# Last products: sums of block 1 ahead of block 2's operands, other load order, weight pairs in other weights, distances loaded apart

### Which function is being tuned?

```python
def _moe2_ref(x, w_gate, w_val, w_out):          # x: 2304 x 512, w_gate and w_val: 512 x 1536
    gate = 1.0 / (1.0 + np.exp(-(x @ w_gate)))
    val = x @ w_val
    return (gate * val @ w_out).astype(np.float32)   # w_out: 1536 x 512
# before it, the position bias: psi_rel = log1p(abs(i - j)), psi_i = log1p(max(i, 1)),
# h = relu(psi_rel / psi_i * w1 + b1), bias = h @ w2
```

### What does the change do?

The distances are loaded first and by themselves, then the hidden weights, then the rows; the loads of attention wait for the distances. The pairs of `w_out` go with weights 1, 2, 4, 6, 8 and 10 instead of 2 to 7, and `load_b(0)` is issued in the last weight instead of two weights before, behind `load_b(2)`. In the last products, `load_sum(4)` is issued behind the loads of block 2, and for block 1 alone the sums and the copy stand ahead of block 2's operands.

```diff
     def sync_start(self, sp):
+        S = self.S
+        sp.dma_start(self.dist, self.logs[:, 0:S]).then_inc(self.log_loaded, 16)
         sp.dma_start(self.hid[:], self.hidden).then_inc(self.hid_loaded, 16)
-        sp.dma_start(self.log[:], self.logs).then_inc(self.log_loaded, 16)
+        sp.dma_start(self.log[:, S:], self.logs[:, S:]).then_inc(self.rows_loaded, 16)
...
         nc.vector.tensor_scalar(self.u[:], self.dist, self.hid[:, 1:2], None, ALU.mult).then_inc(self.u_done, 1)
+        dve.wait_ge(self.rows_loaded, 16)
...
         made.sync_start(sp)
+        sp.wait_ge(made.log_loaded, 16)
         given.load_qk(sp, 0)
...
-    TSTEPS = range(2, 2 + PAIRS)
-    assert TSTEPS.stop < up2.N - 2
+    TSTEPS = (1, 2, 4, 6, 8, 10)
+    assert len(TSTEPS) == PAIRS and TSTEPS[-1] < up2.N - 1
...
-            if i == 2:
-
-                sp.wait_ge(acts.lo_done[3], 12)
             if i - 1 in TSTEPS:
-                last2.store_pair(sp, i - 1 - TSTEPS.start)
+                last2.store_pair(sp, TSTEPS.index(i - 1))
             if i in TSTEPS:
-                last2.load_pair(sp, i - TSTEPS.start)
-            if i == TSTEPS.stop + 1:
+                if i == TSTEPS[0]:
+                    sp.wait_ge(acts.lo_done[3], 12)
+                last2.load_pair(sp, TSTEPS.index(i))
+            if i == up2.N - 1:
+
+                sp.wait_ge(up2.prod, up2.prod_of(CH * i - 1, 6))
+                last2.load_b(sp, 2)
                 sp.wait_ge(last2.t_stored, 32 * PAIRS)
                 last2.load_b(sp, 0)
-            if i == up2.N - 1:
-
-                sp.wait_ge(up2.prod, up2.prod_of(CH * i - 1, 6))
-                last2.load_b(sp, 2)
                 up2.raw_free(sp, up2.N + 1)
...
-        last2.load_sum(sp, 4)
         sp.wait_ge(up2.r_stored[3], 16 * up2.pairs)
         load_a(2)
+        last2.load_sum(sp, 4)
         last2.load_sum(sp, 6)
...
         for k in range(1, RES):
+            if k == 1:
+                u2_of(k)
+                v_of(k)
             a_sums(k + 1, 0, 4)
             a_low(k + 1, (0, 1))
-            u2_of(k)
+            if k > 1:
+                u2_of(k)
             a_low(k + 1, (2,))
-            v_of(k)
+            if k > 1:
+                v_of(k)
             a_low(k + 1, (3, 4))
...
         for k in range(1, RES):
+            if k == 1:
+                p1_of(k)
             a_high(k + 1, (0, 1))
-            p1_of(k)
+            if k > 1:
+                p1_of(k)
```

More of the change, by code:

```diff
@@ L104, in __init__ @@
         self.one = None
-        self.log_loaded = sem("log_loaded")
+        self.log_loaded, self.rows_loaded = sem("log_loaded"), sem("rows_loaded")
         self.hid_loaded = sem("hid_loaded")
@@ L1465, in sync @@
                 up2.load_raw(sp, i + 2)
-            if i == 2:
-                sp.wait_ge(acts.lo_done[3], 12)
             if i - 1 in TSTEPS:
-                last2.store_pair(sp, i - 1 - TSTEPS.start)
+                last2.store_pair(sp, TSTEPS.index(i - 1))
             if i in TSTEPS:
-                last2.load_pair(sp, i - TSTEPS.start)
-            if i == TSTEPS.stop + 1:
-                sp.wait_ge(last2.t_stored, 32 * PAIRS)
-                last2.load_b(sp, 0)
+                if i == TSTEPS[0]:
+                    sp.wait_ge(acts.lo_done[3], 12)
+                last2.load_pair(sp, TSTEPS.index(i))
             if i == up2.N - 1:
@@ L1479, in sync @@
                 last2.load_b(sp, 2)
+                sp.wait_ge(last2.t_stored, 32 * PAIRS)
+                last2.load_b(sp, 0)
                 up2.raw_free(sp, up2.N + 1)
@@ L1532, in gpsimd @@
             if i - 1 in TSTEPS:
-                last2.pair_sums(pool, i - 1 - TSTEPS.start)
+                last2.pair_sums(pool, TSTEPS.index(i - 1))
     def vector(dve):
@@ L1761, in vector @@
             if i in TSTEPS and c == 3:
-                last2.pair_low(dve, i - TSTEPS.start)
+                last2.pair_low(dve, TSTEPS.index(i))
             if i == up2.N - 1 and c in (1, 2):
@@ L1915, in scalar @@
             if i in TSTEPS and c == 3:
-                last2.pair_high(act, i - TSTEPS.start)
+                last2.pair_high(act, TSTEPS.index(i))
             if i == up2.N - 1 and c:
```

### Where does the old version spend its time?

The page is one execution under the profiler, slowest core; times in us unless marked ns, Lnnn a source line. Parts: engine busy times, 40 slices in busy tenths (PEclk is TensorE's granted clock), DMA queues, the critical chain, the costliest instruction groups (busy, mean ns, idle before and its releaser), DMA issues.

```text
span 998.1 us, 23432 instructions
## 1 busy us (share of the span) xinstructions
PE 955.8 (96%) x9390; PEld 889.0 (89%) x9390; DVE 720.4 (72%) x1522; ACT 463.3 (46%) x1041; POOL 251.2 (25%) x373
## 2 busy tenths in 40 slices
PE   6889999999999999999999999999999999989998
PEld 2547887787779999999999999999999999979998
DVE  7997678876778875866847657686867667777872
ACT  5898888878774211112235551414233233442440
POOL 0134656555577302110010041332222110000000
PEclk9999999999999999999999999999999999999999
DMA  5875546453131031121343212344535116965441
GB/s 155 309 227 152 190 154 199 130 147 111 49 109 48 22 118 26 42 93 65 107 126 98 72 43 93 88 163 144 178 128 166 71 51 199 342 198 169 123 133 43
DMA packets 105868, 126.79 MB, mean 127 GB/s; under 512 B 8224, under 2 KB 72864, under 8 KB 105760
## 3 DMA queue, kind: packets, MB, share of 16 engines
q1 hardware_dynamic: 105760, 125.29, 40.0%
HBM read 77.41 MB, written 47.86 MB: 126 GB/s over the span
## 4 chain that ended last, share of the span: by engine, by line
PE 83%; DVE 9%; issue 2%; DMA 2%; ACT 1%; POOL 1%; SPq 1%; DVEq 0%; POOLq 0%
PE bank L1969 44%; PE bank L1999 11%; PE at_score L690 8%; PE bank L1989 8%; PE at_out L714 6%; DVE at_prob L523 4%; PE pb_acc L272 2%; PE at_turn_lower L651 2%; PE at_score L272 1%; DMA scratch_g<-u_r 1%; ACT bias_out L247 1%; PE at_score L683 1%; DMA a_sums<-scratch_g 1%; DVE u_r L1582 1%; DVE pb_unit L221 1%
## 5 line engine op out<-in xcount | busy, mean ns | idle before, releaser
L1969 PE MATMUL bank<-t_hi,u_hi 128*128 128x288 f32 x1176 | 347.1, 295 | 5.3 <-DVE u_v L1559 4.3
L1969 PE MATMUL bank<-t_hi,u_lo 128*128 128x288 f32 x1176 | 346.9, 295 | 0.0
L1969 PE MATMUL bank<-t_lo,u_hi 128*128 128x288 f32 x1176 | 346.6, 295 | 0.0
L1969 PEld LDWEIGHTS bank<-t_hi,u_hi 128*128 128x128 f32 x1176 | 220.9, 188 | 8.4 <-DVE u_v L1559 6.3
L1969 PEld LDWEIGHTS bank<-t_lo,u_hi 128*128 128x128 f32 x1176 | 221.0, 188 | 0.0
L1969 PEld LDWEIGHTS bank<-t_hi,u_lo 128*128 128x128 f32 x1176 | 221.0, 188 | 0.0
L1791 ACT COPY u_p<-bank 128x288 f32<-128x288 f32 x84 | 33.1, 394 | 228.4 <-PE bank L1969 228.4
L523 DVE CUSTOM_DVE_ANT_0 at_prob<-at_score,ai_bias 128x576 f32<-128x576 f32 x128 | 91.8, 754 | 44.1 <-PE at_score L690 42.3
L493 POOL TENSOR_SCALAR at_prob<-at_prob,at_rinv 128x576 f32<-128x576 f32 x128 | 93.9, 746 | 89.7 <-DVE at_rinv L531 89.6
L1999 PE MATMUL bank<-b_hi,a_hi 128*128 128x256 f32 x336 | 95.2, 283 | 4.9 <-DVE last_v L1628 3.0
L578 ACT ACTIVATE at_prob<-at_prob,at_low 128x576 f32<-128x576 f32 x128 | 98.4, 774 | 0.0
(11 more groups left out here) (138 smaller groups left out, 1816.8 us busy)
## 6 DMA issues: line engine op xcount, KB each, us to landing
scratch_g<-u_r SPq DMA_DIRECT2D x24, 576.0 KB, 2.9
scratch_bias<-bias_out SPq DMA_DIRECT2D x36, 295.5 KB, 4.7
ai_qkv<-in_qkv SPq DMA_DIRECT2D x16, 608.0 KB, 5.5
scratch_h<-u_r SPq DMA_DIRECT2D x12, 576.0 KB, 2.9
h_raw<-scratch_h SPq DMA_DIRECT2D x8, 864.0 KB, 4.9
ai_qkv<-in_qkv SPq DMA_DIRECT2D x16, 320.0 KB, 5.6
ai_bias<-scratch_bias SPq DMA_DIRECT2D x16, 288.0 KB, 2.9
u_raw<-in_moe_w SPq DMA_DIRECT2D x36, 128.0 KB, 3.1
```

What stands on the lines that cost most here:

```text
L1969: last = nc.tensor.matmul(to, w[:, weight, kt], t[c][:, act, kt], start=(k < 4 and kt == 0 and s == 0), stop=(kt == 1 and s == 2), skip_gr ...
```

### How long did it take before?

| what | value |
|---|---|
| median of 3 runs (lowest, highest) | 999.69 us (998.84, 1001.63) |
| the profiled execution: its time, its span | 999.86 us, 998.1 us |
| TensorE busy | 955.8 us (96%), granted clock 0.998 of full speed |
| VectorE, ScalarE, GpSimd busy | 720.4 us, 463.3 us, 251.2 us |
| chain that ended last, by engine | PE 83%, DVE 9%, issue 2%, DMA 2% |
| stretch 837 to 862 us | PE busy 24.10 of 25 us, DVE 23.24, DMA share 0.95 at 289 GB/s |
| stretch 787 to 837 us | PE busy 50.00 of 50 us, DMA share 0.25 and 0.28 |
| loads of `b_raw` between 800 and 885 us | 3 of 768 KB, 8.5 us from issue to landing |

### What was expected?

TensorE was taken to bound the second up projection and last products, so only its stops count: gains of 7.1 us less 2.6 us of new waits give 4.5 us, 999.7 to 995.2 us, range 992.0 to 999.6 us.

### Faster or slower?

The kernel needs nearly the same time, 0.27% more.

The changed kernel takes 1001.97 us (median of 22 runs, 1000.45 to 1003.97), the kernel before 999.85 us (median of 22 runs): a ratio of 1.0027, with a 95% interval of 1.002 to 1.0034. One run of the kernel before, at 1538.02 us, was a slow one and is not in the ratio; the others took 997.72 to 1002.13 us. The changed kernel is slower, by 2.1 us in the medians and by some 2.7 us in the ratio. The profiled execution took 1002.5 us, its span is 1000.7 us against 998.1 us before. Its mean granted clock is 0.993 of full speed, where it was 0.998.

The account below looks back on a forecast made before the run.

Parts of the forecast that it names:

- Start: At the kernel's start, the distances no longer share a transfer with the rows: 0.6 us of its 3.16 us back.
- Pairs in other weights: Second up projection: four of six weight pairs move to other weights, worth about 1.5 of 2.7 us of `u_v` stops.
- Block 1's stops: Last products, block 1: copy and sums ahead of block 2's operands remove TensorE's waits for `last_v` and `last_p`, 5.0 us.
- Cost of the added transfers: Last weight: 0.77 MB of load and 1.05 MB of stores added, up to 6 us; 2.6 us of new TensorE waits charged.
- The other side: Late `b_raw0` holds ScalarE and VectorE; block 0 4 us late, sum 4 5 us: 9 lost against 7.1, about 1001.6 us.

### Why was the prediction wrong?

995.2 us was forecast, most likely faster by over 0.3%; 1001.97 us was measured, slower by 0.27%, which the forecast's own classes count as "within 0.3%" (chance 0.23). The main cause: the sixth weight pair's stores (1.05 MB) and the load of `b_raw0` (0.77 MB) were moved into the last weight of the second up projection. Between 826 and 842 us the queue moved 4.78 MB instead of 2.99. The first store of `scratch_g` in that weight took 9.78 us, block 0's loads wait for its end, and ScalarE, VectorE and with them TensorE waited for those: TensorE stood 4.65 us before block 0 against 0.90 before, and then ran at half the clock. With the sixth pair and `b_raw0` one weight earlier, and all the rest of the change kept, the kernel took 997.6 us, a ratio of 0.9975 (0.9962 to 0.9987) to the kernel before.

Two steps of the forecast failed, by about 4 us each: the 5.0 us that it took as won in block 1, of which little came, and the 2.6 us that it charged for late operands, where the traces show 6.5 us.

- **Start: about right.** 0.6 us were forecast from the distances' own transfer. In the changed kernel's trace the second up projection begins 0.68 us earlier than in the kernel before. One pair of traces does not settle tenths: in the traces of the six other kernels with the same start it was between -0.05 and 1.08 us.
- **Pairs in other weights: right, too small.** 1.5 us were forecast from TensorE's stops on `u_v`; the shift of the same instructions between the two traces is 3.1 us over the weights (from 0.68 to 3.77 us). With the pairs put back it stayed at 0.9 us from the first weight to the last, so the gain is that of the places. (Four of six pairs were said to move; by the diff five do, only the third keeps its weight.)
- **Block 1's stops: the step that failed first.** The forecast took 5.0 us as removed because VectorE's and ScalarE's sums stood behind block 2's operands. They did, and the waits for `last_v` and `last_p` are gone, but block 2's transfers were not moved with them. With sum 4 (a sum of blocks of `w_out`, for block 1's fourth product) behind block 2's loads TensorE waits 4.2 us for sum 4. With sum 4 put back ahead of them, it waits 3.5 us for c22, the next sum on VectorE, still behind that work. With the weight pairs and sum 4 put back, so that only the start and block 1's order were left, it waited 3.4 us for c22; with c22 ahead as well, 3.0 us for the sum v of block 2, and the time was the same (ratios of 0.9989 and 0.9988). With the start and block 1's order alone the kernel gained 0.11% (ratio 0.9989, 0.998 to 0.9998), or 1.1 us, and its trace gives 0.5 us of that to the start.
- **What set the end instead.** Before and after, the end comes a nearly fixed time after a landing: 119.6 to 120.5 us after block 2's loads land, or 118.1 to 118.7 us after sum 4 where that is the later (116.5 us in the one case in which the clock did not fall). The landing was that of block 2's loads at 877.61 us before and that of sum 4, put behind them, at 882.07 us after: TensorE was 3.3 us ahead at the end of the up projection, yet what it needed came 4.5 us later. That the landing is the cause is argued from seven traces that agree; no run moved a landing with nothing else.
- **Cost of the added transfers: mis-sized.** 2.6 us were charged for late operands, less than half of the 6 us that the forecast itself worked out for the added bytes (its 1.82 MB at 289 GB/s make 6.3). The two stops are 4.65 and 4.2 us; the second stands where 5.0 us of stops stood before, so the new cost is what was lost up to block 0's end: 0.5 us in the last weight, 3.75 us at the stop and 2.3 us by the clock, together 6.5 us. The forecast called the stretch full already, from the 25 us behind 837 us; the bytes were added from 826 us on, where 187 GB/s had moved before and 299 GB/s moved after.
- **The other side: near in time, partly by luck.** The forecast's way to a slower kernel (block 0 late by 4 us, sum 4 by 5, 1001.6 us) has two stops of about the measured size. But it had `b_raw0` hold up ScalarE and VectorE, and it still counted the 5.0 us of block 1 as won. ScalarE did wait 4.4 us for `b_raw0`, and that cost about the 0.5 us lost in the last weight; block 0 was late because its own loads were.
- **The clock was left out.** Behind the stop before block 0 TensorE ran some 4.8 us of work at 0.50 of full speed, which cost the 2.3 us by which block 0's end fell back further than its start. A half clock behind the stops in block 1 was there before as well (0.50 from 886 to 888 us), so that one is no difference. The Trainium skill, page "TensorE: Matmul & The Clock Gate", section "HAM oscillation — how this bites in real kernels", says that waits for transfers can make the clock oscillate between its two levels; the trace agrees, with 1.00 falling to 0.50 in the stop and back to 0.96 at 857 us.

The sum from the traces: 3.8 us won at weight 11, 0.5 us lost in it, 3.75 us at block 0's start (4.65 against 0.90), 2.3 us by the clock; block 1 gives and takes the same. That is 2.7 us lost, and the spans differ by 2.6.

That the order in the queue was not the fault was tried: with the same bytes, but two of the weight loads behind block 0's loads, the store took 6.5 us and block 0 no longer stopped, but ScalarE waited 9.4 us for the weights, TensorE stopped 5.1 us one chunk sooner, and the kernel took 1001.4 us (ratio 1.0017, 1.0004 to 1.003). The Trainium skill, page "DMA: Bandwidth & Descriptors", section "Two DMAs through the same engine are not ordered", says that descriptors in one queue of one DMA engine start in order but are pipelined. The traces fit the order of starting: the store took 9.78 us with two more loads of 768 KB ahead of it and 6.5 us without.

### What carries over to other kernels?

A wait that names an engine may only show where that engine's line of work stands; ask what started the work it was busy with. If that is a transfer, putting other work ahead of it can just move the wait to the next item of the same line, as it did here, and leave the end where the landing puts it. Before moving a transfer, count the bytes that the stretch already carries and follow the store that others wait for; and price a new stop of TensorE with the half clock that may follow it (2.3 us behind one of 4.65 us here), not with its length alone.

### What did the runs show of the hardware?

Where transfers were piled up, the engine that issues was held up too. The same kind of issue (384 KB of `scratch_g`) took 0.76 us on SyncE at 870.11 us in the changed kernel, where 19 GB/s moved from 869 to 871 us; 3.20 us at 846.39 us, where 317 GB/s moved from 846 to 850 us; and 5.46 us at 844.40 us in the kernel with the same bytes in another order, with 358 GB/s from 844 to 850 us. SyncE issued nothing else in that time.

The clock did not fall at every stop: in the changed kernel it was 0.50 after stops of 4.65 and 4.2 us, in the kernel with the other order it stayed at 1.00 around a stop of 2.5 us. In the kernel before it stayed at 1.00 after the stop of 2.0 us in block 1 and was 0.50 after the stop of 3.0 us that followed it.
